# Who makes the high parts of the second MLP's weights in a three-stage float32 kernel: ScalarE at fixed steps, or GpSimd in its own order

### Which function is being tuned?

```python
x = attention(q, k, v, mem_k, mem_v)          # chunked, softmax over 8 + 56 keys; 3072 tokens x 512
# first MLP, d_ff 2048
h = x @ w_in
r = np.maximum(h, 0.0)
x = (s * (r * r) + b) @ w_out
# second MLP, d_ff 1536
g = x @ w_gate
silu = g * (1.0 / (1.0 + np.exp(-g)))
return (silu * (x @ w_val)) @ w_out2
```

### What was edited?

GpSimd no longer casts. ScalarE makes each unit's high part, behind its own work of steps 2, 5, 6, 7, 9, 10, 11, 13 and 14 of blocks 1 to 4. The waits that stood ahead of the cast go with it, and ScalarE also waits for the unit's load and for the unit's sums. The rest of the unit stays with GpSimd.

```diff
+UNIT_STEPS = [2, 5, 6, 7, 9, 10, 11, 13, 14]
...
+        def unit_part(u, i, n=1):
+            return unit_raw[u % 2][:, i * P:(i + n) * P]
+
+        def unit_parts(u):
+
+            return (unit_part(u, 1, 7), PARTS) if UNITS[u][1] < 2 else (unit_part(u, 0, 4), D)
+
+        def unit_sums(u):
+
+            return 4 * sum(w < 2 for _, w, _ in UNITS[:u + 1])
...
             def make_unit(u):
...
-                if u % UNITS_OF_BLOCK == 0:
-
-                    pool.wait_ge(stored, 16 * (u // UNITS_OF_BLOCK + 2))
-                else:
-                    pool.wait_ge(unit_hi_stored, 16 * u)
-                    pool.wait_ge(unit_lo_ready, u)
-                nc.gpsimd.tensor_copy(unit_hi[:, 0:columns].bitcast(F32R), parts).then_inc(unit_hi_ready, 1)
+                parts, columns = unit_parts(u)
                 pool.wait_ge(unit_hi_ready, u + 1)
...
+            def unit_high(u):
+                parts, columns = unit_parts(u)
+                act.wait_ge(unit_in[u % 2], 16 * (u // 2 + 1))
+                act.wait_ge(unit_summed, unit_sums(u))
+                if u % UNITS_OF_BLOCK == 0:
+
+                    act.wait_ge(stored, 16 * (u // UNITS_OF_BLOCK + 2))
+                else:
+                    act.wait_ge(unit_hi_stored, 16 * u)
+                    act.wait_ge(unit_lo_ready, u)
+                nc.scalar.copy(unit_hi[:, 0:columns].bitcast(F32R), parts).then_inc(unit_hi_ready, 1)
+
             def mlp1_block(t, with_attention, splits):
                 first = NPAIR * (t + 1)
                 for f in range(NF1):
...
                     if not with_attention:
                         prepare_second(f)
+                    if 0 < t <= len(UNITS) // UNITS_OF_BLOCK and f in UNIT_STEPS:
+                        unit_high(UNITS_OF_BLOCK * (t - 1) + UNIT_STEPS.index(f))
```

More of the change, by code:

```diff
@@ L417, in _ @@
                 split_weight(n)
-            def unit_part(u, i, n=1):
-                return unit_raw[u % 2][:, i * P:(i + n) * P]
             def make_unit(u):
@@ L424, in make_unit @@
                 pool.wait_ge(unit_in[u % 2], 16 * (u // 2 + 1))
-                sums = 4 * sum(w < 2 for _, w, _ in UNITS[:u])
+                sums = unit_sums(u - 1)
                 if what < 2:
@@ L438, in make_unit @@
                     pool.wait_ge(unit_summed, sums + 4)
-                    parts, columns = unit_part(u, 1, 7), PARTS
-                else:
-                    parts, columns = unit_part(u, 0, 4), D
-                if u % UNITS_OF_BLOCK == 0:
-                    pool.wait_ge(stored, 16 * (u // UNITS_OF_BLOCK + 2))
-                else:
-                    pool.wait_ge(unit_hi_stored, 16 * u)
-                    pool.wait_ge(unit_lo_ready, u)
-                nc.gpsimd.tensor_copy(unit_hi[:, 0:columns].bitcast(F32R), parts).then_inc(unit_hi_ready, 1)
+                parts, columns = unit_parts(u)
                 pool.wait_ge(unit_hi_ready, u + 1)
```

### Where does the old version spend its time?

One profiled execution on the slowest core, in us unless ns is written; L12 is line 12 of the kernel. 1 busy time (PEld: TensorE's weight loads), 2 busy tenths in 40 slices (PEclk: granted clock), 3 DMA queues, 4 the chain that ended last, 5 costly groups with the idle time before them and its releaser, 6 DMA issues.

```text
span 1179.5 us, 16542 instructions
## 1 busy us (share of the span) xinstructions
PE 1156.0 (98%) x6432; PEld 941.8 (80%) x6432; DVE 659.6 (56%) x875; ACT 410.3 (35%) x669; POOL 369.2 (31%) x346
## 2 busy tenths in 40 slices
PE   7999999999999999999999999999999999999998
PEld 6788788878878887888887788887888887888887
DVE  4654545555554555542246666667576567566665
ACT  5654433443343444335344222223212223222111
POOL 3653344215434421540034431114241114111110
PEclk9999999999999999999999999999999999999999
DMA  8533344345434433530314544444744445544442
GB/s 257 146 115 94 121 157 143 116 140 181 153 112 146 154 117 139 174 131 36 125 72 158 191 157 156 154 156 172 264 154 154 154 155 185 203 161 161 161 161 107
DMA packets 44139, 176.63 MB, mean 150 GB/s; under 512 B 5024, under 2 KB 5408, under 8 KB 36384
## 3 DMA queue, kind: packets, MB, share of 16 engines
q1 hardware_dynamic: 35136, 84.10, 21.1%
q0 software_dynamic: 7776, 84.94, 19.7%
q10 hardware_dynamic: 1152, 6.55, 1.4%
HBM read 134.68 MB, written 40.89 MB: 149 GB/s over the span
## 4 chain that ended last, share of the span: by engine, by line
PE 88%; DVE 7%; DMA 2%; ACT 1%; issue 1%; POOL 1%; ACTq 0%; DVEq 0%
PE ps L641 9%; PE ps L644 9%; PE ps L643 9%; PE ps L595 8%; PE ps L596 7%; PE ps L597 7%; PE ps L570 7%; PE ps L572 7%; PE ps L571 7%; PE ps L662 5%; PE ps L660 5%; PE ps L661 5%; PE ps L563 2%; PE ps L551 2%; PE ps L538 1%; DMA wv_parts<-w_in_scratch 1%
## 5 line engine op out<-in xcount | busy, mean ns | idle before, releaser
L1043 DVE TENSOR_TENSOR c_half<-ps,c_half 128x512 f32<-128x512 f32 x180 | 124.1, 690 | 78.4 <-PE ps L644 75.5
L988 DVE TENSOR_SCALAR hid<-hid,sb_col 128x512 f32<-128x512 f32 x96 | 67.8, 706 | 162.8 <-ACT hid L795 162.8
L595 PE MATMUL ps<-hid_hi,w_hi 128*128 128x512 f32 x384 | 154.2, 402 | 3.1 <-DVE hid_lo L996 3.1
L570 PE MATMUL ps<-x_hi,w_hi 128*128 128x512 f32 x384 | 153.5, 400 | 0.0
L571 PE MATMUL ps<-x_lo,w_hi 128*128 128x512 f32 x384 | 150.6, 392 | 0.0
L572 PE MATMUL ps<-x_hi,w_lo 128*128 128x512 f32 x384 | 150.5, 392 | 0.0
L596 PE MATMUL ps<-hid_lo,w_hi 128*128 128x512 f32 x384 | 150.1, 391 | 0.0
L597 PE MATMUL ps<-hid_hi,w_lo 128*128 128x512 f32 x384 | 149.8, 390 | 0.0
L469 POOL TENSOR_TENSOR sg<-c_half,sg 128x512 f32<-128x512 f32 x54 | 69.7, 1292 | 222.8 <-ACT sg L853 221.8
L793 ACT ACTIVATE hid<-ps 128x512 f32<-128x512 f32 x96 | 57.3, 597 | 187.5 <-PE ps L572 187.5
L1073 DVE TENSOR_TENSOR acc<-ps,acc 128x512 f32<-128x512 f32 x120 | 81.6, 688 | 62.2 <-PE ps L662 62.1
(11 more groups left out here) (99 smaller groups left out, 1946.7 us busy)
## 6 DMA issues: line engine op xcount, KB each, us to landing
wg_parts<-w_in_scratch POOLq DMA_DIRECT2D x18, 1792.0 KB, 8.9
wv_parts<-w_in_scratch POOLq DMA_DIRECT2D x18, 1792.0 KB, 7.6
w_in_scratch<-y_sb SPq DMA_DIRECT2D x48, 448.0 KB, 2.6
wo<-w_out_scratch POOLq DMA_DIRECT2D x18, 1024.0 KB, 5.2
stage<-w SPq DMA_DIRECT2D x68, 256.0 KB, 3.6
k_sb<-k_t SPq DMA_DIRECT2D x20, 384.0 KB, 3.8
v_sb<-v_t SPq DMA_DIRECT2D x20, 384.0 KB, 3.4
x_scratch<-y_sb ACTq DMA_DIRECT2D x6, 1024.0 KB, 3.9
```

Source lines behind the costliest of these rows:

```text
L570: nc.tensor.matmul(bank, hi, x_hi[:, k, :], start=(k == 0), stop=False)
L595: nc.tensor.matmul(y_ps[d], hi, hid_hi[:, f % 4, :], start=(f == 0), stop=False)
```

### How long did it take before?

| | |
|---|---|
| median of 3 runs | 1181.62 us (1180.78 to 1182.47) |
| the profiled execution: its time, its span | 1181.36 us, 1179.5 us |
| PE (TensorE matmuls) busy | 1156.0 us, 98% |
| DVE (VectorE) | 659.6 us, 56% |
| ACT (ScalarE) | 410.3 us, 35% |
| POOL (GpSimd) | 369.2 us, 31% |
| granted TensorE clock, mean | 0.997 |
| GpSimd's 36 casts for the units, sum | 31.0 us |
| ScalarE's cast of 128x512 (`hid_hi`) | 0.62 us |
| VectorE's normalisation of the probabilities (L944), shortest, median, longest | 0.95, 2.05, 2.88 us |
| VectorE's subtraction of the maxima (L923), mean over 232 to 434 us | 1.45 us |
| ScalarE's waits for a tile ahead of its relu, 130 to 530 us | 124.8 us in 55 waits, the longest 3.8 |
| TensorE's waits for `hid_lo`, 130 to 530 us | 1.5 us in 4 |
| share of PE in the chain that ended last | 88%; DVE 7%, DMA 2%, ACT 1%, POOL 1% |

### What was expected?

The prediction took TensorE to set the time in the four changed blocks: 1181.6 us less 6.7 of waits and 3.5 of lost clock, plus 2 for ScalarE's casts, gives 1173.4. It predicted 1173.5 us, 1170 to 1181 in 8 of 10 cases.

### Faster or slower?

The kernel now needs 0.95% less time.

| | before | after |
|---|---|---|
| median | 1181.2 us (1180.47 to 1182.47, 4 runs) | 1170.47 us (1169.47 to 1171.81, 4 runs) |
| ratio | 1 | 0.9905, 95% interval 0.9891 to 0.9919 |
| span of the profiled execution | 1179.5 us | 1168.6 us |
| VectorE busy | 659.6 us | 604.5 us |
| ScalarE busy | 410.3 us | 436.3 us |

The change makes the kernel faster by about 11 us, 0.95%.

The account below looks back on a forecast made before the run.

Parts of the forecast that it names:

- four waits for the normalised probabilities: Changed blocks: TensorE's four waits of the transposes, longest 2.3 us, would all go, saving 6.7 us.
- Clock lost at the starts of blocks 1 and 3: Over 16 us in each block the granted clock was 0.89 of the 2.4 GHz level; regaining it saves 3.5 us.
- ScalarE's casts would cost 2 us: Steps 6, 10, 14: casts ahead of the transposes' copy may wait for GpSimd's last sums, six units, 0.3 us each.
- Waits left out of the sum: Changed blocks: TensorE's idle time was taken as nearly all the normalised probabilities' four waits; no other wait got a term.
- The sum: Whole kernel: 1181.6 - 6.7 - 3.5 + 2 = 1173.4 us.
- The way to slower that was named: Steps 6, 10, 14: casts wait 1 to 2 us in all twelve cases, giving about 1185 us; slower had chance 0.09.

### Why was the prediction right in direction and cause, and too small in size?

The main cause. Before, GpSimd prepared weights in the first two steps of each of blocks 1 to 4, beside the softmax that VectorE makes there, and VectorE's operations there became long. The subtraction of the maxima took 2.9 us in place of 0.96 in all four blocks; the normalisation took 2.85, 2.04 and 2.84 us in place of 0.95 in blocks 1, 2 and 3, and in block 4 the small addition ahead of it took 1.25 us in place of 0.17. TensorE stood idle for that at all four blocks' starts, and at two of them ran at a lower clock behind it. The change moved GpSimd's work behind those steps, and the four blocks together took 401.2 us in place of 414.6. That the move and not the change of engine made the gain is shown by two runs: the kernel before, with GpSimd still casting and only the first unit of a block held until step 2, took 1169.1 us, and with all nine casts of a block held to the steps of the change, but on GpSimd, 1170.0 us. The change itself took 1170.5 us, the kernel before 1181.2. In both runs the four blocks took 401.2 us, as in the change.

Why the operations were long. VectorE and GpSimd did not share a resource in proportion, one waited for the other. In the change with each block's first cast put back to step 0, an addition of eight columns that takes 0.17 us alone started at 139.88 and ended at 141.98 us, 0.04 us after GpSimd's subtraction of 139.83 to 141.94. In the kernel before with only the second unit of a block held, the subtraction of the maxima started 0.02 us after GpSimd's subtraction, which ended at 138.87, and ended 0.82 us behind it. Block 4 of the kernel before shows it too, VectorE's addition of eight columns beside GpSimd's subtraction (start, duration, what):

```profile
453.35 1.29 POOL L452 TENSOR_TENSOR y_sb<-stage,y_sb 128x512 fp32r<-128x512 f32 x1 [0.76 <-DMA w_in_scratch<-y_sb]
```

```profile
453.42 1.25 DVE L933 TENSOR_SCALAR row_sum<-row_sum 128x8 f32<-128x8 f32 x1
```

They end at 454.64 and 454.67 us. The profile books such waiting as the operation's own duration, so a long operation of VectorE is to be read with GpSimd's timeline beside it. The Trainium skill, page "SBUF — State Buffer", section "Who interferes with whom", says that VectorE and GpSimd contend for one pair of ports, that the pair is an exclusive lock held for the whole instruction, and that VectorE's operations with two SBUF inputs and those in a two-port mode need it. By that page the second one to start blocks fully, and these durations agree. Whether the addition of eight columns runs in a two-port mode no row shows. The same section of the Trainium skill says that reductions never contend on trn2: before, the sum of the exponentials took 0.95 us beside GpSimd's sums, and 0.95 us in the change with GpSimd idle, which agrees too.

The steps one by one.

- TensorE sets the time in the four blocks, and its four waits for the normalised probabilities go, which the prediction counted at 6.7 us: right. After the change TensorE waits for nothing between 130 and 530 us.
- Clock lost at the starts of blocks 1 and 3, counted at 3.5 us: right in size. The wait in block 1 and the stretch behind it (span, then busy us with instructions of PE, PEld, DVE, ACT, POOL, granted clock, DMA share, GB/s) read before:

```profile
145.27 1.88 PE L551 MATMUL ps<-ident,s_sb 128*96 128x128 f32 x8 [2.29 <-DVE s_sb L944]
```

```profile
145.00:149.00 4.00, 3.73 (x14) 3.24 (x15) 1.96 (x4) 1.63 (x2) 0.00 (x0) 0.57 0.01 4
```

The granted clock was 0.57 on average from 145 to 149 us, at 0.50, the level of 1.2 GHz, for most of it, and 4 x 0.43 is 1.7 us; block 3 had a like wait, 2.26 us, and a like loss. After the change the clock is 1.00 over both blocks' starts.

- ScalarE's casts would cost 2 us, because at steps 6, 10 and 14 they would wait for GpSimd's sums and delay the copy of the transposes: this step failed. The cost measured nothing. The 36 casts never waited for anything that ended after ScalarE was free (idle ahead of them 0.0 us); those of 896 columns took 0.94 us each and those of 512 columns 0.62. Around step 6 of block 1 the change reads, first GpSimd's last sum of the unit, then ScalarE:

```profile
166.88 0.67 POOL L446 TENSOR_TENSOR stage<-stage 128x128 f32<-128x128 f32 x1
```

```profile
167.79 0.94 ACT L796 CAST y_sb<-stage 128x896 fp32r<-128x896 f32 x1
168.98 1.01 ACT L746 COPY pt_sb<-ps 96x1024 f32<-96x1024 f32 x1 [0.25 <-PE ps L552]
```

The sum ends at 167.55, 0.24 us before the cast starts, the cast ends at 168.73, and ScalarE still waits for the transposes. The same 0.24 us stands ahead of all six casts at these steps that need sums. GpSimd's four sums had become short, 0.46 to 0.54 us each on average where they took 0.46 to 0.93, as they met VectorE less; I had priced them at the old durations. At those, 2.56 us for the four in place of 1.92, the cast would have waited some 0.4 us, which is an estimate from these rows and was not run. So ScalarE's new work, 30.0 us, was free.

- Waits left out of the sum: a second step that failed, a term put at nothing. TensorE also waited 1.5 us in those blocks, four times, for `hid_lo`, the low part of a hidden tile, which VectorE makes right behind the slow subtraction of the maxima; that went as well. The line of the kernel before (who, for whom, sum in us, times, longest):

```profile
PE ps L595 <- DVE hid_lo L996: 1.5, 4, 0.5
```

- The sum. For the four blocks it gave 8.2 us and they gained 13.4: 10.2 us of waits and clock, 1.5 of `hid_lo`, and 1.7 that no row books as a wait or as lost clock. These 1.7 us lie around the eight stalls. Matmuls of the stream start 0.23 us apart, so that in block 1 the transposes were due at 142.82 us; they started at 145.27, 2.45 us later, of which the rows book 2.29, and the other seven stalls have the same 0.16 us unbooked, 1.25 us in all. Behind each of the four waits for `hid_lo` the next matmul also starts 0.34 us after the first in place of 0.23, another 0.4 us. Of the 13.4 us the whole kernel shows 10.7 to 11.2, by the medians and by the ratio. In the profile the rest went to the stretch before the blocks (0.8 us) and to the one behind them (1.7 us). Behind them TensorE's waits sum to 4.3 us in the change and to 2.8 before; one wait of 1.6 us for VectorE late in the second MLP is nearly all of the difference, and before TensorE never waited for VectorE there. In the profiles of the four variants the blocks start at 128.9 to 129.2 us (before: 128.25) and the stretch behind them takes 636.8 to 637.6 us (before 636.7). Whether these 2.5 us belong to the change or differ from one execution to the next was not settled. They were not foreseen, so it is luck that the forecast of the whole kernel, 8.1 us of gain, missed by less than that of the four blocks.

The way to slower that was named, the casts at steps 6, 10 and 14 waiting for GpSimd in all twelve cases and TensorE then for the copy of the transposes, did not occur once.

### What carries over to other kernels?

When VectorE and GpSimd both work, ask not how much work each has but which of VectorE's operations stands in the engine-bound part with the least slack, and keep GpSimd silent there; one more wait on GpSimd's side gave the whole gain here (1169.1 us) without moving any work. A change that moves work to another engine also moves it in time: run the old engine at the new times before crediting the engine. Price the waits at the durations that the change will leave, not at the old ones.

### What did the hardware show that I had not expected?

An operation of eight columns on VectorE can take 2.10 us in place of 0.17, when it starts just behind a GpSimd subtraction of 896 columns. And a short wait of TensorE did not lower its clock where a longer one did: with waits of 1.07 us (block 2 before) and 0.8 us (the change with each block's first cast at step 0) the granted clock stayed 1.00 over the blocks' starts. With 2.29 us it fell to 0.50 for about 3 us, which put 1.7 us on top of that wait.
